# Moving eight small SBUF tensors and 32 bytes of filling to the front of SBUF, ahead of all wide tensors

### Which function is being tuned?

```python
def _attn_ref(q, k, v, centroids):            # q, k, v: 2 x 8 x 768 x 64; 16 centroids for each head
    q_assign = np.argmax(np.einsum('bhsd,hcd->bhsc', q_n, c_n), axis=-1)   # q_n, k_n, c_n: normalised
    k_assign = np.argmax(np.einsum('bhsd,hcd->bhsc', k_n, c_n), axis=-1)
    mask = q_assign[:, :, :, None] == k_assign[:, :, None, :]
    scores = np.where(mask, scale * np.matmul(q, k.transpose(0, 1, 3, 2)), -1000000000.0)
    attn = np.exp(scores - np.max(scores, axis=-1, keepdims=True))
    return np.matmul(attn / (np.sum(attn, axis=-1, keepdims=True) + 1e-09), v)

def _moe_ref(x, w_in, w_out, alpha):          # x: 1536 x 512, w_in: 512 x 2048, w_out: 2048 x 512
    h = x @ w_in
    return (np.maximum(h, 0.0) + alpha * np.minimum(h, 0.0)) @ w_out

def _moe2_ref(x, w_in, w_out, a, b):          # the same shapes
    h = x @ w_in; h2 = h * h; h3 = h2 * h
    g = (a[0] + a[1] * h + a[2] * h2 + a[3] * h3) / (1.0 + np.abs(b[0]) * np.abs(h) + np.abs(b[1]) * h2 + 1e-6)
    return g @ w_out
```

### Which lines change?

Eight small tensors of 4 to 64 bytes in a partition (`alpha_c`, `coef`, `neg_coef`, `abs_b`, `one_eps`, `zero_c`, `sums`, `recip`) are named first, and after them a tensor of 32 bytes that nothing uses. Before, the first four wide tensors (`w_hi_a` and `w_lo_a` with 20,480 bytes in a partition each, `x_hi` and `x_lo` with 24,576 each, all multiples of 512) came first, then six of the small ones, then `scratch`, `g_hi`, `g_lo` and `g_f_corr`, then `sums` and `recip`, and then the attention's tensors or `w_hi_b`, `w_lo_b` and `stage`. With the change all wide tensors begin at a multiple of 512 bytes. No instruction is added, removed or reordered.

```diff
@@ -39,6 +39,8 @@
     J_LATE = J - J_EARLY
     PAIRS = N // 2
 
+    PAD = 8
+
@@ -55,16 +57,20 @@
-        w_hi_a = sb("w_hi_a", [P, J_EARLY, 2, DM], F32R)
-        w_lo_a = sb("w_lo_a", [P, J_EARLY, 2, DM], F32R)
-        x_hi = sb("x_hi", [P, KT, TOK], F32R)
-        x_lo = sb("x_lo", [P, KT, TOK], F32R)
         alpha_c = sb("alpha_c", [P, J])
         coef = sb("coef", [P, 4 + 2])
         neg_coef = sb("neg_coef", [P, 4 + 2])
         abs_b = sb("abs_b", [P, 2])
         one_eps = sb("one_eps", [P, 1])
         zero_c = sb("zero_c", [P, 1])
+        sums = sb("sums", [P, 2, T])
+        recip = sb("recip", [P, 2, T])
+        sb("pad", [P, PAD])
+
+        w_hi_a = sb("w_hi_a", [P, J_EARLY, 2, DM], F32R)
+        w_lo_a = sb("w_lo_a", [P, J_EARLY, 2, DM], F32R)
+        x_hi = sb("x_hi", [P, KT, TOK], F32R)
+        x_lo = sb("x_lo", [P, KT, TOK], F32R)
 
 
         scratch = sb("scratch", [P, 6 * BLK])
@@ -74,9 +80,6 @@
         g_f_corr = sb("g_f_corr", [P, 3 * BLK])
         g_f = g_f_corr[:, 0:2 * BLK].rearrange("p (a n) -> p a n", a=2)
         corr = g_f_corr[:, 2 * BLK:3 * BLK]
-        sums = sb("sums", [P, 2, T])
-        recip = sb("recip", [P, 2, T])
-
```

### What does the profiler show before the change?

One profiled execution on the slowest core, in us unless ns is written; L12 is line 12 of the kernel. 1 busy time (PEld: TensorE's weight loads), 2 busy tenths in 40 slices (PEclk: granted clock), 3 DMA queues, 4 the chain that ended last, 5 costly groups with the idle time before them and its releaser, 6 DMA issues.

```text
span 786.5 us, 11286 instructions
## 1 busy us (share of the span) xinstructions
PE 778.0 (99%) x3751; PEld 660.9 (84%) x3751; DVE 534.7 (68%) x800; ACT 465.3 (59%) x722; POOL 293.8 (37%) x330
## 2 busy tenths in 40 slices
PE   8999999999999999999999999999999999999998
PEld 5998999999999888888888888888888888888886
DVE  6788878888875443353333533389988788879886
ACT  4776778878886001021111423388888888888876
POOL 7886888998873896000000453520000000000000
PEclk9999999999999999999999999999999999999999
DMA  8645464564512332000000333200000100010001
GB/s 222 175 123 145 112 195 125 133 174 140 127 45 75 102 109 79 1 0 0 0 0 0 87 103 106 81 28 1 0 1 1 53 0 0 0 53 1 1 0 54
DMA packets 30311, 52.16 MB, mean 66 GB/s; under 512 B 9181, under 2 KB 11322, under 8 KB 30266
## 3 DMA queue, kind: packets, MB, share of 16 engines
q1 hardware_dynamic: 30266, 51.59, 23.1%
HBM read 29.40 MB, written 3.19 MB: 41 GB/s over the span
## 4 chain that ended last, share of the span: by engine, by line
PE 96%; DVE 3%; issue 0%; ACT 0%; DVEq 0%; ACTq 0%
PE ps L215 34%; PE ps L1278 17%; PE ps L1292 17%; PE ps L781 5%; PE ps L814 4%; PE ps L858 4%; PE ps L866 4%; PE ps L827 4%; PE ps L859 4%; PE ps L741 2%; DVE row_max L1129 1%; PE ps L879 1%; DVE probs_lo L413 0%; DVE eq L1118 0%; PE ps L759 0%
## 5 line engine op out<-in xcount | busy, mean ns | idle before, releaser
L221 ACT ACTIVATE g_hi<-g_f_corr 128x512 fp32r<-128x512 f32 x95 | 60.1, 632 | 213.3 <-PE ps L1278 195.5
L225 DVE TENSOR_TENSOR g_lo<-g_f_corr,g_hi 128x512 fp32r<-128x512 f32 x95 | 67.3, 708 | 81.7 <-ACT g_hi L221 81.7
L997 ACT ACTIVATE probs_hi<-ps 128x768 fp32r<-128x768 f32 x96 | 78.0, 813 | 51.2 <-PE ps L827 50.5
L1129 DVE TENSOR_REDUCE row_max<-ps 128x1 fp32r<-128x768 f32 x96 | 90.9, 948 | 22.6 <-PE ps L781 22.3
L215 PE MATMUL ps<-x_hi,w_hi_b 128*128 (+1 forms) x264 | 104.9, 397 | 0.0
L215 PE MATMUL ps<-x_lo,w_hi_b 128*128 (+1 forms) x264 | 104.6, 396 | 0.0
L215 PE MATMUL ps<-x_hi,w_lo_b 128*128 (+1 forms) x264 | 104.5, 396 | 0.0
L1525 POOL TENSOR_TENSOR w_lo_b<-stage,w_hi_b 128x512 fp32r<-128x512 f32 x44 | 57.6, 1319 | 47.1 <-ACT w_hi_b L1411 45.3
L233 DVE TENSOR_SCALAR g_f_corr<-ps,alpha_c 128x512 f32<-128x512 f32 x48 | 36.0, 750 | 57.3 <-PE ps L215 57.2
L413 DVE TENSOR_TENSOR probs_lo<-ps,probs_hi 128x768 fp32r<-128x768 f32 x64 | 60.6, 947 | 12.1 <-ACT ps L1000 11.9
L413 POOL TENSOR_TENSOR probs_lo<-probs,probs_hi 128x768 fp32r<-128x768 f32 x32 | 58.7, 1834 | 21.3 <-ACT probs L1000 21.3
(11 more groups left out here) (155 smaller groups left out, 1943.8 us busy)
## 6 DMA issues: line engine op xcount, KB each, us to landing
stage<-in_moe_w_in SPq DMA_DIRECT2D x27, 256.0 KB, 2.7
stage<-in_moe_w_out SPq DMA_DIRECT2D x27, 256.0 KB, 2.8
g_f_corr<-in_qk SPq DMA_DIRECT2D x16, 384.0 KB, 3.5
op_a<-head_hi SPq DMA_DIRECT2D x32, 192.0 KB, 3.1
v_raw<-in_v SPq DMA_DIRECT2D x16, 192.0 KB, 2.5
op_b<-head_hi SPq DMA_DIRECT2D x16, 192.0 KB, 2.9
op_b<-head_lo SPq DMA_DIRECT2D x16, 192.0 KB, 3.2
scratch<-spread SPq DMA_DIRECT2D x16, 192.0 KB, 4.0
```

Source lines behind the costliest of these rows:

```text
L221: act.activation(g_hi[:, j % 2], g_f[:, j % 2], ACT.Copy).then_inc(g_hi_made, 1)
L225: dve.tensor_tensor(g_lo[:, j % 2], g_f[:, j % 2], g_hi[:, j % 2].bitcast(F32), ALU.subtract)\
L997: act.activation(probs_hi[:, g % P_RING], scores(g), ACT.Exp, scale=SCALE).then_inc(exp_hi_made, 1)
L1129: dve.tensor_reduce(row_max[:, t:t + 1], guard_at(m, t), AX.XY, ALU.max).then_inc(guard_taken, 1)
```

### How fast was the old version?

| | |
|---|---|
| time, median of 3 runs | 787.82 us (787.8 to 788.41) |
| the profiled execution | 788.34 us, span 786.5 us |
| TensorE matmuls busy | 778.0 us (99%) |
| VectorE, ScalarE, GpSimd busy | 534.7, 465.3, 293.8 us (68%, 59%, 37%) |
| granted TensorE clock | full in all 40 slices |
| chain that ended last | PE 96%, DVE 3% |

### Faster or slower?

The edit saved 1.7% of the run time.

The changed kernel took 774.6 us (median of 6 runs, 773.9 to 775.11) against 787.81 us before (787.72 to 788.48), a ratio of 0.9828 with a 95% interval of 0.9818 to 0.9839. That is 1.7% faster. The profiled execution took 774.27 us with a span of 772.4 us, and its TensorE clock was granted in full in all 40 slices, as before.

What follows compares the result with a forecast made beforehand. The prediction took TensorE to bound the kernel; 11 us from the MLPs and 2 us from the attention made 13 us, so 787.8 - 13 = 775 us, with a range of 769 to 785 us.

Steps and rivals of the forecast that it cites:

- TensorE bounds the kernel, so only a change of a matmul's pace can move the end.: Whole kernel: three MLP lines are 68% of the chain, attention's six matmul lines another 25%; no instruction is removed.
- Groups of x with w_a at 2.73 us show the pace that all groups will have.: MLP matmuls: 2.73 us per 12 is the pace with both operands well placed, expected for all groups afterwards.
- The MLPs give 11 us.: MLP lines L215, L1278 and L1292: gains of 5, 2 and 4 us from groups reaching 2.73 us.
- x with w_b: L215: 66 groups go from 2.81 to 2.73 us, gaining 0.08 us each, or 5 us.
- g with w_a: L1278 and L1292: 30 groups gain 0.07 us each, 2 us.
- g with w_b: L1278 and L1292: 66 groups at 2.79 us gain 0.06 us each, 4 us.
- The attention gives 2 us.: Attention's 384-column lines, about 195 us: the same 2.5% would be 5 us, 2 counted because VectorE and ScalarE exchange data.
- Both operands well placed: MLP matmuls: the condition taken to give 2.73 us per group, against 2.79 to 2.81 us elsewhere.
- The rival, that the move takes the fast pace from x with w_a.: Its 30 groups lose 0.07 us each, 2 us, and nothing else gains: 790 us; chance of slower 0.05.

### Why was the prediction right, and what it had only half right?

**The cause.** The kernel became 13.2 us faster (787.81 to 774.6 us) because the two SBUF operands of its MLP matmuls now begin at the same offset modulo 256 bytes. Before, the early weights (w_a) and x were at 128 modulo 512, the hidden values (g) at 352 and the late weights (w_b) at 480; only the pair of x with w_a had equal offsets. Here the high and low parts of a tensor count as one, as they share an offset. TensorE runs the MLP matmuls in groups of 12 that read one slice of weights with either x or g. A matmul of 512 columns took 2.790 / 12 = 232.5 ns on average and now takes 2.720 / 12 = 226.7 ns; 190 groups of 12 back to back give 190 x 0.070 = 13.3 us. That the multiple of 512 bytes and the place of the small tensors are not the cause is shown by two runs: with all wide tensors shifted to 32 modulo 512 together the kernel took 774.38 us, and with the small tensors left in their old place and only 32 and 128 bytes of filling, so that the wide tensors began at 128 or 384, it took 774.55 us. That the relation is the cause is shown by a third: with g alone shifted by 32 bytes in the changed kernel it took 784.28 us.

**The time, point by point.**

- *TensorE bounds the kernel, so only a change of a matmul's pace can move the end.* This held. Busy time of the matmuls fell by 13.6 us and that of VectorE rose by 0.2 us.
- *Groups of x with w_a at 2.73 us show the pace that all groups will have.* This held nearly, and was the step that made the forecast. The profile before had the experiment in it already: the same line, the same shapes, the same clock, and only the weights' tensor different, at 2.73 and 2.81 us for a group and 391 and 397 ns for a matmul. The pace reached was 2.72 us. But 2.73 us was among the fastest of its kind: only 7 of the 30 groups of x with w_a took that or less before, and their mean was 2.76 us, worked out from their starts, though their own offsets were equal. Beside slow groups a fitting group does not show the full pace.
- *The MLPs give 11 us.* They gave 13.2 us. The parts, from the means of all groups: x with w_b 5.7 us (forecast 5), g with w_a 2.3 us (2), g with w_b 4.3 us (4), and x with w_a 1.0 us (nothing). The last part was left out because 2.73 us was taken for all 30 groups; the others are small by the 0.01 us between 2.73 and 2.72 us and by rounding.
- *The attention gives 2 us.* The part ahead of the MLPs gave 0.8 us, and the reason behind the term was wrong. I took the attention's operands to be as badly placed as g and w_b, and cut the gain for waits on other engines. But its six matmul lines of 384 columns read tensors that all began at 480 modulo 512 already: they had equal offsets before, and by the cause above there was nothing to gain. Where the 0.8 us come from stays open. That the attention's matmuls hardly gained is seen in their durations, here for the two lines of the product with the values, after the change:

```profile
L861 PE MATMUL ps<-probs_hi,v_hi 128*128 128x384 f32 x192 | 64.9, 338 | 0.0
L862 PE MATMUL ps<-probs_hi,v_lo 128*128 128x384 f32 x192 | 64.4, 335 | 0.0
```

Before they were at 339 and 336 ns, while the 512-column matmuls of g with w_a went from 396 to 389 ns. The two misses, 2.2 us too few and 1.2 us too many, partly cancelled, which was luck: the sum of 13 us stands against 14.1 us between the two profiled spans and 13.2 us between the medians.

- *"Both operands well placed".* The words left open what well placed means. Read as alignment of each operand, which is how I first tested it, it was wrong; a shift of all wide tensors by 32 bytes cost nothing.
- *The rival, that the move takes the fast pace from x with w_a.* It did not, since x and w_a moved together and their difference stayed 0. A look at what the change does to differences would have ruled it out beforehand.

**Why a difference of offsets can matter at all.** The traces show two reads of SBUF at a time: while one matmul streams its moving operand, the weights of the next are loaded, and the load begins within 0.01 us of the matmul. A weight load takes 187 to 189 ns with every layout, and lies under the 227 to 234 ns from one matmul's start to the next one's. The Trainium skill, in "SBUF — State Buffer", section "Who interferes with whom", gives TensorE two independent read ports, one for each. Read so, offsets of one against the other would cost nothing; the runs do not agree with this reading, with 226.7 ns for equal offsets and up to 234 ns (2.81 / 12) for others, and the measurement decides. The slower x groups beside slow g groups fit a conflict between a matmul's stream and the next one's weight load. With g alone shifted, the last matmul of x ahead of a group with g as weights took 237 ns in the second MLP and those before it 227 ns, although x and its own weights agree. But the same trace has places that this does not explain, as the first matmul of x behind a group with g in the first MLP (about 240 ns, where stream and loads agree). So the mechanism is argued, not shown: no run separates it from a conflict between a matmul's own two reads.

The Trainium skill, in "TensorE: Matmul & The Clock Gate", section "Step-by-step: what each phase is for", puts a matmul of 512 columns at about 216 ns back to back. No layout here came to that; the best is 226.7 ns, and what holds the rest of it stays open.

### What carries over to other kernels?

When TensorE sets the end and a line's matmuls run at two paces at the same granted clock, compare the SBUF offsets of the two operands modulo 256 bytes, and fill between tensors until all that meet in a matmul agree; here 160 bytes of filling in all were worth 1.7%, and moving or aligning the tensors added nothing. Small tensors named between wide ones are what breaks the agreement, and each pair of tensors that meet has to be checked, since one family out of step costs its own groups and slows its neighbours (with g alone out of step by 32 bytes, 9.7 of the 13.2 us were lost). Look also for pairs that agree already, as the attention's did here: by this rule they have nothing to gain. The rule was measured with fp32r operands and matmuls of 512 columns with a weight load before each; other types and shapes were not tried.

### What did the runs show of the hardware that I had not expected?

- The cost depends on the difference of the operands' offsets, not on either offset. With a difference of 0 or 256 bytes a group took 2.72 to 2.73 us beside other such groups. Taken modulo 256 bytes and without regard to which operand is ahead, the others were 32 bytes (g with w when g alone was shifted; g with w_a before), 96 (x with w_b before) and 128 (g with w_b before; x and g with w_b with one filling of 32 bytes): their means were 2.78 to 2.81 us. A difference of 64 bytes was not tried; that 128 is slow speaks against a rule by a divisor of 128.
- The cost is nearly a step and hardly grows: 32 bytes of difference (2.79 to 2.81 us) cost as much as 96 or 128.
- A slow group makes the group beside it slower, though that one's own operands agree: 2.73 to 2.76 us in place of 2.72 us when g alone was out of step, and 2.76 us on average for x with w_a in the kernel before.
